# Scores of the block maxima with 128 queries per product instead of 64, in an attention and two-MLP kernel

## The chip, the cores and the metric

The kernel runs on one core of one Trainium2 chip. The metric is the device time of one execution in microseconds (us), where lower is better. Everything stands in float32; the large products of the two MLPs are made from float32r pieces, a high and a low part of each operand, in three products each.

## The reference

A sparse attention over q, k and v of shape (2, 8, 768, 64) is followed by two MLPs over the 1536 tokens of width 512. Cut to what matters here:

```python
block, window = (32, 16)
k_sum = k.reshape(B, H, nb, block, D).max(axis=3)          # 24 block maxima of the keys
v_sum = v.reshape(B, H, nb, block, D).mean(axis=3)
scores_l = scale * np.matmul(q, k.transpose(0, 1, 3, 2))   # kept where |i - j| < 16
scores_s = scale * np.einsum('bhsd,bhnd->bhsn', q, k_sum) + np.log(block)
a = softmax over [masked scores_l, scores_s]
attn = a @ [v, v_sum]
x = relu(x @ w_in) ** 2 @ w_out                            # first MLP, d_ff 2048
y = (P(h) / (Q(h) + 1e-6)) @ w_out, h = x @ w_in           # second MLP, cubic over quadratic
```

Each query has 24 scores against block maxima (`scores_s`). These are what the change makes in another way.

## The kernel before

**Attention.** Two heads share the 128 partitions: features of head h = 0 stand in partitions 0 to 63, those of h = 1 in 64 to 127. There are 8 such head pairs (`NB`), each with 768 queries. Queries go in blocks of `QW` = 64, and a block sees a window of 96 keys (`KW`) and the 24 block maxima (`NBLK`), so 120 columns of scores (`COLS`). A group G is four query blocks (`GU`) of both heads; three groups make a head pair, 24 groups make the attention (`GROUPS`).

For a group, TensorE (PE) does the following, each step in its own function:

- `scores(G)`: 8 products of 64 queries by 96 keys (line 501), then 8 products of the same 64 queries by the 24 maxima (line 510). The stationary operand is q (64 rows by 64 columns), the moving one is keys or maxima. With row half h of the array and column half e, the four products (e, h) lie in four different quarters of the array. The scores of two neighbouring blocks (e = 0, 1) stand one under the other in the 128 partitions of a PSUM bank, and heads have a bank each.
- `turn(G)`: four transposes of the normalised probabilities (line 535).
- `output(G)`: 8 products with the values (line 551), 64 columns wide, over 120 rows.
- for a head pair, once each: `summary(n)` (line 521), 12 products of 32 columns for the means of the values, and `gather(n)` (line 528), one product.
- `keep_busy` (line 590): products over a cleared tile, five in all, before and between the first groups.

A float32 product stands in the trace as two weight loads and two matmuls. So the 8 products of line 510 are x16 there, and the 24 groups give x384.

**Order.** It is written out by hand on each engine. PE's loop over G is: turn(G), scores(G + 4), summary or gather if one is due, output(G). The scores of groups 0, 1 and 2 stand ahead of the loop, as do `summary(0)` and `gather(0)`; round G = 0 has scores(3) and, behind output(0), scores(4). In the last four rounds there are no more scores, and parts of the first hidden products of the MLP (line 565) stand in their place. Then come the two MLPs (lines 565, 633, 650), PE's alone but for short waits.

**Who waits for the scores.** The last product of line 510 raises `s_done`. Then VectorE (DVE) adds the mask and finds the row extreme (`masked`, line 937), ScalarE (ACT) takes the exponential (`exps`, line 715), DVE sums and inverts (`guard`, line 946, `invert`, line 950), GpSimd (POOL) multiplies (`normalise`, line 385), PE turns, ACT copies the turned tile to SBUF (line 741), and PE makes the output. POOL's `spread` (line 368) copies the sums of the values beside the window. At the start, DVE's order is masked(0), masked(1), masked(2), guard(0), invert(0).

Of the kernel before, what the change touches and what calls it, by code (L numbers as in the profile page):

```python
# [28 lines left out]
P = 128  # L29
B, H, S, D = 2, 8, 768, 64  # L30
BLOCK, BAND = 32, 16
PAIRS = H // 2
QW = 64
KW = QW + 2 * BAND
NW = S // QW
NBLK = S // BLOCK
COLS = KW + NBLK
GU = 4
# [39 lines left out]
def done(credits, i):  # L78

    return credits + i + 1  # L80


def build(nc, qT, kT, vw, w1, w2, coef_a, coef_b, out):
# [43 lines left out]
    q, kraw, vwin = [], [], []  # L127
# [6 lines left out]
    ksum = [places[1](f"ksum{r}", [P, NBLK]) for r in range(RING)]  # L134
# [32 lines left out]
    sps, tps, ops, vps = [bank[2:4], bank[4:6]], bank[6], bank[0:2], bank[7]  # L167
# [305 lines left out]
    def _(pe):  # L473
        mm = nc.tensor.matmul
# [4 lines left out]
        def scores(G):  # L479

            n, gi = divmod(G, GPB)
            r = n % RING
            if n == 0 and gi < 2:
                pe.wait_ge(q_first[gi], 16)
            if gi == 0:
                if n > 0:
                    pe.wait_ge(q_in[r], 16 * (n // RING + (r > 0)))
                if n == 0:
                    pe.wait_ge(edges, 1)
                    for part in range(GPB):  # L490
                        pe.wait_ge(k_first[part], 16)
                else:
                    pe.wait_ge(k_in[r], 16 * (n // RING + (r > 0)))
            pe.wait_ge(s_free, done(2, G - 2))

            for j in range(GU // 2):
                for e in range(2):
                    w = GU * gi + 2 * j + e
                    for h in range(2):
                        rows = slice(D * h, D * h + D)  # L500
                        mm(sps[G % 2][h][QW * e:QW * e + QW, j * COLS:j * COLS + KW], q[r][rows, QW * w:QW * w + QW],  # L501
                           kraw[r][rows, QW * w:QW * w + KW], start=True, stop=True)
            if gi == 0:
                pe.wait_ge(ksum_done, GPB * (n + 1))
            for j in range(GU // 2):
                for e in range(2):
                    w = GU * gi + 2 * j + e
                    for h in range(2):
                        rows = slice(D * h, D * h + D)
                        last = mm(sps[G % 2][h][QW * e:QW * e + QW, j * COLS + KW:(j + 1) * COLS],  # L510
                                  q[r][rows, QW * w:QW * w + QW], ksum[r][rows, :], start=True, stop=True)
            last.then_inc(s_done, 1)

        def summary(n):
# [78 lines left out]
        for cols in WARM:  # L593
            keep_busy(cols)
        pe.wait_ge(consts, 4)
        scores(0)
        scores(1)
        keep_busy(P)
        scores(2)
        pe.wait_ge(means_done, 1)  # L600
        summary(0)
# [546 lines left out]
```

## Time and profile before

| | |
|---|---|
| median of 3 runs | 594.79 us (594.13 to 596.59) |
| profiled execution, its time | 592.65 us |
| profiled execution, its span | 590.6 us |
| PE busy | 583.6 us, 99% of the span |
| PE weight loads busy (PEld, beside PE) | 479.7 us, 81% |
| DVE, ACT, POOL busy | 409.2, 290.4, 154.4 us |
| attention | from 0 to about 69 us of the span |

The span is what the hardware profiler saw between the first and the last instruction; the execution's own time is 2.05 us longer. In the rows, PE is the matmul itself and PEld the load of its stationary operand, which runs beside the matmul ahead of it. An idle time in brackets names what ended it. A row of the timeline merges neighbours: its second column is the time from the start of the first to the end of the last. The recorded durations of neighbouring matmuls overlap, since they are pipelined.

### The profile page before, as it was taken

The page shows a single profiled execution, that of the slowest core. Times are in us where ns is not written, and L with a number is a line of the kernel's source. Part 1 is how long each engine was busy: PE and PEld are TensorE (multiplying, and loading weights), DVE is VectorE, ACT ScalarE, POOL GpSimd, SP SyncE. Part 2 cuts the span into 40 slices and gives each one's busy share as a digit, 9 for nine tenths or more (in the row PEclk, how much of TensorE's full clock was granted, in tenths as well). Part 3 has the DMA queues.
Part 4 walks back from the last instruction along what each step waited for, and adds up shares of the span by engine and source line. Part 5 has one row for each costly group of instructions (what it writes and reads, how often), then busy time and mean ns, then how long its engine had stood idle before and what let it go on. Part 6 is the DMA issues. An engine that isn't in the chain of part 4 may idle for free.

```text
span 590.6 us, 10634 instructions
## 1 busy us (share of the span) xinstructions
PE 583.6 (99%) x3770; PEld 479.7 (81%) x3770; DVE 409.2 (69%) x790; ACT 290.4 (49%) x613; POOL 154.4 (26%) x159
## 2 busy tenths in 40 slices
PE   8999999999999999999999999999999999999997
PEld 5888788888888888888888888888888888888885
DVE  6898796673433323456666888888888888888885
ACT  5999410110311011311102887677777767877775
POOL 3779900000400000400000364353332212221221
PEclk9999999999999999999999999999999999999999
DMA  7886550000000000023322200000100000100001
GB/s 231 254 268 192 177 210 0 1 0 1 1 0 0 0 0 0 18 90 107 107 75 103 72 0 1 0 1 0 72 0 0 0 0 0 72 0 1 0 1 71
DMA packets 11618, 31.42 MB, mean 53 GB/s; under 512 B 1600, under 2 KB 2112, under 8 KB 11584
## 3 DMA queue, kind: packets, MB, share of 16 engines
q1 hardware_dynamic: 11296, 30.68, 15.8%
q8 instruction: 24, 0.39, 0.3%
q10 hardware_dynamic: 288, 0.26, 0.1%
q14 instruction: 10, 0.08, 0.0%
HBM read 27.79 MB, written 3.15 MB: 52 GB/s over the span
## 4 chain that ended last, share of the span: by engine, by line
PE 97%; ACT 1%; issue 0%; DVE 0%; POOL 0%; DVEq 0%
PE bank L565 44%; PE bank L633 22%; PE bank L650 22%; PE bank L551 2%; PE bank L535 2%; PE bank L501 2%; PE bank L521 1%; PE bank L510 1%; PE bank L590 1%; ACT prob L715 0%; PE bank L528 0%; POOL prob L385 0%; DVE hlo L1088 0%; POOL vwin L368 0%; ACT habs L815 0%
## 5 line engine op out<-in xcount | busy, mean ns | idle before, releaser
L565 PE MATMUL bank<-xhi,whi 128*128 (+1 forms) x384 | 149.9, 390 | 0.0
L565 PE MATMUL bank<-xhi,wlo 128*128 (+1 forms) x384 | 149.4, 389 | 0.0
L565 PE MATMUL bank<-xlo,whi 128*128 (+1 forms) x384 | 149.4, 389 | 0.0
L732 ACT ACTIVATE hsq<-bank 128x512 f32<-128x512 f32 x48 | 28.8, 600 | 213.2 <-PE bank L565 213.1
L443 POOL TENSOR_TENSOR denom<-denom,habs 128x512 f32<-128x512 f32 (+1 forms) x49 | 65.9, 1345 | 246.2 <-ACT denom L820 246.2
L565 PEld LDWEIGHTS bank<-xhi,wlo 128*128 128x128 f32 x384 | 72.1, 188 | 15.0
L565 PEld LDWEIGHTS bank<-xlo,whi 128*128 128x128 f32 x384 | 72.1, 188 | 14.8
L565 PEld LDWEIGHTS bank<-xhi,whi 128*128 128x128 f32 x384 | 72.1, 188 | 14.8
L650 PE MATMUL bank<-whi,hhi 128*128 128x512 f32 x192 | 75.0, 390 | 0.6 <-DVE hlo L1088 0.6
L1088 DVE TENSOR_TENSOR hlo<-ratio,hhi 128x512 fp32r<-128x512 f32 (+1 forms) x49 | 51.0, 1042 | 34.7 <-ACT hhi L803 34.6
L650 PE MATMUL bank<-whi,hlo 128*128 128x512 f32 x192 | 74.7, 389 | 0.0
L650 PE MATMUL bank<-wlo,hhi 128*128 128x512 f32 x192 | 74.7, 389 | 0.0
L633 PE MATMUL bank<-hhi,whi 128*128 128x512 f32 x192 | 74.7, 389 | 0.0
L633 PE MATMUL bank<-hlo,whi 128*128 128x512 f32 x192 | 74.7, 389 | 0.0
L633 PE MATMUL bank<-hhi,wlo 128*128 128x512 f32 x192 | 74.7, 389 | 0.0
L980 DVE TENSOR_TENSOR hsq<-hsq 128x512 f32<-128x512 f32 x48 | 34.6, 720 | 50.0 <-ACT hsq L732 50.0
L983 DVE TENSOR_SCALAR hhi<-hsq 128x512 fp32r<-128x512 f32 x48 | 21.5, 447 | 62.7 <-PE bank L633 62.5
L433 POOL TENSOR_TENSOR xlo<-xraw,xhi 128x512 fp32r<-128x512 f32 x12 | 19.3, 1626 | 161.6 <-ACT xraw L773 161.6
L815 ACT ACTIVATE habs<-bank 128x512 f32<-128x512 f32 x48 | 28.9, 603 | 52.7 <-PE bank L565 52.7
L650 PEld LDWEIGHTS bank<-whi,hhi 128*128 128x128 f32 x192 | 36.1, 188 | 9.1 <-issue 1.3
L633 PEld LDWEIGHTS bank<-hhi,whi 128*128 128x128 f32 x192 | 36.1, 188 | 7.6
L650 PEld LDWEIGHTS bank<-whi,hlo 128*128 128x128 f32 x192 | 36.0, 188 | 7.6
(80 smaller groups left out, 888.5 us busy)
## 6 DMA issues: line engine op xcount, KB each, us to landing
wraw<-w SPq DMA_DIRECT2D x29, 512.0 KB, 3.4
vwin<-vw SPq DMA_DIRECT2D x16, 288.0 KB, 3.7
out<-osb SPq DMA_DIRECT2D x12, 256.0 KB, 2.1
kraw<-kT SPq DMA_DIRECT2D x7, 384.0 KB, 4.4
q<-qT SPq DMA_DIRECT2D x7, 384.0 KB, 4.2
wraw<-w SPq DMA_DIRECT2D x6, 256.0 KB, 4.8
kraw<-kT SPq DMA_DIRECT2D x2, 128.0 KB, 2.9
q<-qT SPq DMA_DIRECT2D x1, 256.0 KB, 3.9
```

Of the source, the lines that this page charges most:

```text
L433: g.tensor_tensor(xlo[part], xraw[part], xhi[part].bitcast(F32), ALU.subtract).then_inc(ylo_done, 1)
L443: g.tensor_tensor(denom[:, i, cols], denom[:, i, cols], habs[:, i, cols], ALU.mult).then_inc(q_done, 1)
L501: mm(sps[G % 2][h][QW * e:QW * e + QW, j * COLS:j * COLS + KW], q[r][rows, QW * w:QW * w + QW], kraw[r][rows, QW * w:QW * w + KW], start=T ...
L535: last = nc.tensor.transpose(tps[0:COLS, u * P:(u + 1) * P], prob[r][:, u, :], ident[:, :])
L565: last = mm(hps[j % 2][:, :], W[a][:, j, kt * P:(kt + 1) * P], X[b][:, kt, bass.ds(CH * c, CH)], start=kt == 0 and i == 0, stop=kt == KT - ...
L633: last = mm(acc[dt][:, :], W[a][:, j, KT * P + dt * P:KT * P + (dt + 1) * P], HID[b][:, j % 2, :], start=j == 0 and i == 0, stop=j == FT - ...
L650: last = mm(acc[t][:, :], HID[a][:, j % 2, t * P:(t + 1) * P], W[b][:, j, KT * P:], start=j == 0 and i == 0, stop=j == FT - 1 and i == 2)
L732: a.activation(hsq[:, i, :], hps[i][:, :], ACT.Relu).then_inc(h_free, 1)
L815: a.activation(habs[:, i, :], hps[i][:, :], ACT.Abs).then_inc(abs_done, 1)
L980: d.tensor_tensor(hsq[:, i, :], hsq[:, i, :], hsq[:, i, :], ALU.mult).then_inc(sq_done, 1)
L983: d.tensor_scalar(hhi[:, i, :], hsq[:, i, :], 1.0, None, ALU.mult).then_inc(hi_done, 1)
L1088: d.tensor_tensor(hlo[:, i, cols], ratio[:, cols], hhi[:, i, cols].bitcast(F32), ALU.subtract).then_inc(g_ready, 1)
```

## The change

The 8 products of 64 queries against the block maxima become 4 products of 128 queries: two neighbouring blocks, e = 0 and e = 1, are one stationary operand of 128 columns. Their result fills the 128 partitions that the two products filled. The products with the window keys (line 501) stay as they are, since each block has its own window. The `s_done` of the group is raised by the last of the new products.

```diff
             for j in range(GU // 2):
-                for e in range(2):
-                    w = GU * gi + 2 * j + e
-                    for h in range(2):
-                        rows = slice(D * h, D * h + D)
-                        last = mm(sps[G % 2][h][QW * e:QW * e + QW, j * COLS + KW:(j + 1) * COLS],
-                                  q[r][rows, QW * w:QW * w + QW], ksum[r][rows, :], start=True, stop=True)
+                w = GU * gi + 2 * j
+                for h in range(2):
+                    rows = slice(D * h, D * h + D)
+                    last = mm(sps[G % 2][h][:, j * COLS + KW:(j + 1) * COLS],
+                              q[r][rows, QW * w:QW * w + P], ksum[r][rows, :], start=True, stop=True)
             last.then_inc(s_done, 1)
```

PE's order before, ahead of the loop and in round G = 0. A name has its buffer's number; the sizes are those of the result in PSUM, partitions by columns:

```order
L501 MATMUL bank<-kraw_63,q_62 64x96 x8
L510 MATMUL bank<-ksum_74,q_62 64x24 x8
L521 MATMUL bank<-vwin_64,means 32x128 x12
L590 MATMUL bank<-probT_81 128x256
L528 MATMUL bank<-sums,pick 32x128
L590 MATMUL bank<-probT_81 128x256
L535 MATMUL bank<-ident,prob_77 120x128 x4
L501 MATMUL bank<-kraw_66,q_65 64x96 x8
L510 MATMUL bank<-ksum_75,q_65 64x24 x8
L551 MATMUL bank<-probT_81,vwin_64 64x64 x8
```

The same place with the change (lines behind the edit have moved up by one):

```order
L501 MATMUL bank<-kraw_63,q_62 64x96 x8
L509 MATMUL bank<-ksum_74,q_62 128x24 x4
L520 MATMUL bank<-vwin_64,means 32x128 x12
L589 MATMUL bank<-probT_81 128x256
L527 MATMUL bank<-sums,pick 32x128
L589 MATMUL bank<-probT_81 128x256
L534 MATMUL bank<-ident,prob_77 120x128 x4
L501 MATMUL bank<-kraw_66,q_65 64x96 x8
L509 MATMUL bank<-ksum_75,q_65 128x24 x4
L550 MATMUL bank<-probT_81,vwin_64 64x64 x8
```

Nothing has moved to another place: only the shape and the number of the one kind are others, and a product of 64 by 64 is now followed by one of 64 rows by 128 columns. Before, lines 501 and 510 had one shape of stationary operand. The other engines' orders are unchanged.

## Rows read from the trace of the kernel before

**Rows 1.** The page: busy times, and the chain that ended last by engine.

```profile
PE 583.6 (99%) x3770; PEld 479.7 (81%) x3770; DVE 409.2 (69%) x790; ACT 290.4 (49%) x613; POOL 154.4 (26%) x159
PE 97%; ACT 1%; issue 0%; DVE 0%; POOL 0%; DVEq 0%
```

**Rows 2.** Busy time by stretch: rounds 2 to 19, all engines.

```profile
17.08:58.88 41.80, 41.80 (x1101) 34.08 (x1099) 36.84 (x220) 40.90 (x178) 33.30 (x45) 1.00 0.78 242
```

**Rows 3.** Timeline, PE's matmuls, one round (start us, us, engine, line, operation, tiles, shapes, count).

```profile
53.86 0.38 PE L535 MATMUL bank<-ident,prob 128*120 128x128 f32 x2
54.17 0.56 PE L501 MATMUL bank<-kraw,q 64*64 64x96 f32 x16
54.55 0.38 PE L510 MATMUL bank<-ksum,q 64*64 64x24 f32 x16
54.86 0.86 PE L521 MATMUL bank<-vwin,means 96*32 96x128 f32 x24
```

**Rows 4.** Timeline, the weight loads of the same round.

```profile
54.17 0.37 PEld L501 LDWEIGHTS bank<-kraw,q 64*64 64x64 f32 x16 [0.17 <-DVE lowest L937]
54.47 0.35 PEld L510 LDWEIGHTS bank<-ksum,q 64*64 64x64 f32 x16
54.86 0.59 PEld L521 LDWEIGHTS bank<-vwin,means 96*32 96x32 f32 x24
55.65 0.55 PEld L551 LDWEIGHTS bank<-probT,vwin 120*64 120x64 f32 x16 [0.20 <-ACT probT L741]
```

**Rows 5.** Lines 510, 590, 521 and 535, weight loads: duration ns minimum/median/maximum.

```profile
L510 PEld LDWEIGHTS bank<-ksum,q x384: 129/135/228, 5.2 to 57.4; 64*64 64x64 f32 x192
L590 PEld LDWEIGHTS bank<-probT x10: 186/209/337, 1.8 to 10.9; 120*128 120x128 f32 x10
L521 PEld LDWEIGHTS bank<-vwin,means x192: 106/110/110, 9.0 to 55.3; 96*32 96x32 f32 x192
L535 PEld LDWEIGHTS bank<-ident,prob x96: 133/137/140, 11.1 to 66.5; 128*120 128x120 f32 x96
```

**Rows 6.** Timeline in very short windows: one load and two loads of line 590, of line 535, then batches of line 510.

```profile
9.83 0.19 PEld L590 LDWEIGHTS bank<-probT 120*128 120x128 f32 x1 [0.20 <-issue]
...
9.83 0.30 PEld L590 LDWEIGHTS bank<-probT 120*128 120x128 f32 x2 [0.20 <-issue]
...
51.59 0.19 PEld L535 LDWEIGHTS bank<-ident,prob 128*120 128x120 f32 x2
...
54.47 0.15 PEld L510 LDWEIGHTS bank<-ksum,q 64*64 64x64 f32 x4
...
54.55 0.27 PEld L510 LDWEIGHTS bank<-ksum,q 64*64 64x64 f32 x12
```

**Rows 7.** Timeline, PEld of line 551 where neither summary nor gather stands ahead, and PE.

```profile
38.87 0.38 PE L510 MATMUL bank<-ksum,q 64*64 64x24 f32 x16
...
39.23 0.20 PEld L551 LDWEIGHTS bank<-probT,vwin 120*64 120x64 f32 x4
```

**Rows 8.** Timeline of the start, PE, PEld, DVE and POOL.

```profile
5.36 0.58 PE L510 MATMUL bank<-ksum,q 64*64 64x24 f32 x16
...
7.78 0.38 PE L510 MATMUL bank<-ksum,q 64*64 64x24 f32 x16
9.04 0.86 PE L521 MATMUL bank<-vwin,means 96*32 96x128 f32 x24 [0.89 <-issue]
...
11.34 0.60 PE L535 MATMUL bank<-ident,prob 128*120 128x128 f32 x4
...
12.80 0.58 PEld L551 LDWEIGHTS bank<-probT,vwin 120*64 120x64 f32 x16 [0.28 <-ACT probT L741]
...
16.45 0.58 PEld L551 LDWEIGHTS bank<-probT,vwin 120*64 120x64 f32 x16 [0.45 <-ACT probT L741]
...
8.41 0.28 DVE L937 CUSTOM_DVE_ANT_0 prob<-bank,mask 128x120 f32<-128x120 f32 x1 [0.24 <-PE bank L510]
...
9.68 0.99 POOL L385 TENSOR_TENSOR prob<-prob,inverse 128x480 f32<-128x480 f32 x1 [5.29 <-DVE inverse L950]
```

## The prediction

> **What bounds the kernel now.** I read the page first. PE is busy for 99% of the span and makes up 97% of the chain that ended last [rows 1]. But a busy PE need not be a PE at its best, so the question is what one group costs it, and whether another engine would cap or cover a difference. The busy time by stretch, taken over rounds 2 to 19 (18 calls of `scores`, from 17.08 to 58.88 us), has PE at 41.80 of 41.80 us and ACT at 40.90 [rows 2]. So PE sets the pace there, and ACT is only 0.9 us behind it. What makes PE slower in this stretch counts in full. What makes it faster counts for 0.9 us at most, then ACT binds. How near ACT is shows where line 551 follows line 510 directly [rows 7]: its load comes 0.02 us before line 510's end (38.87 + 0.38 = 39.25, against 39.23) and not 0.07 us before as elsewhere (below); it waits 0.05 us for ACT's copy. From 59 us on no scores are left, and the MLPs run on PE alone; what is lost before passes through to the end.
>
> **One round of PE, read closely.** The timeline of the matmuls [rows 3] beside that of the weight loads [rows 4] shows two kinds of passage from one line to the next:
>
> - Same shape, 501 to 510: line 501 ends at 54.17 + 0.56 = 54.73, and line 510's first load starts at 54.47, so 0.26 us before that end. The load hides behind the matmuls ahead.
> - Other shape: 535 to 501, end 53.86 + 0.38 = 54.24, load at 54.17; 510 to 521, end 54.93, load at 54.86; 521 to 551, end 55.72, load at 55.65. Each time the load starts 0.07 us before the end. Nothing is loaded ahead.
>
> All these waits were over long before (DVE's extremes, ACT's copy), so the names in brackets are not the cause: the same 0.07 us stands behind every change of shape.
>
> **The change, part by part.** A product of 64 rows by 128 columns has another shape than line 501's 64 by 64, and the change puts it right behind line 501 in each of the 24 groups.
>
> *Term 1, the new change of shape.* No row shows the passage from 64 by 64 to 64 by 128. Its bounds are the two kinds above: 0.26 us before the end (no cost) or 0.07 us (0.19 us lost per group). I take 0.19, since all three pairs of unlike shapes in these rows behave so. The Trainium skill says the same as a rule ("TensorEngine Tiling (Array Packing)", Key Properties): a change of tiling mode, not only of tile, drains the engine. By it the 0.19 us are due, and the drains that the trace has agree with it; without it this term would be nothing.
>
> *Term 2, wider loads.* Loads last 110 ns for 32 columns (line 521), 135 for 64 (line 510) and at least 186 for 128 (line 590) [rows 5]: 0.8 ns per column over a fixed part. Two loads of line 590 take 0.30 us where one takes 0.19, so they stand 0.11 us apart; line 510's batches stand (0.27 - 0.15) / 2 = 0.06 us apart [rows 6]. Line 510 has 16 loads in four batches of four, one for each quarter of the array. The changed one has 8 loads: with one in each row half, again four batches, now of two. So half the instructions make no fewer batches, and each is twice as wide. From the first batch to the last it is 0.35 - 0.15 = 0.20 us now [rows 4, 6] and 3 x 0.11 = 0.33 us then: 0.13 us more. The last load is longer by 186 - 135 = 51 ns, less some 13 ns for two loads fewer in its batch: 0.04 us more. The other bound is line 535: its loads of 120 columns take 137 ns, and two stand 0.05 us apart [rows 5, 6]. By that row term 2 would be about nothing. I take line 590's, since it too is a float32 product in two passes, while line 535 is a transpose.
>
> The matmuls themselves (24 columns) hide behind the loads, before and after. PSUM gets the same bytes, and `s_done` comes once as before. **Sum: 0.19 + 0.13 + 0.04 = 0.36 us per group.**
>
> *Rounds 2 to 19.* 18 x 0.36 = 6.5 us. In four of them the 0.05 us wait for ACT is used up: less 0.2 us. DVE's `masked` follows 0.36 us later, but its exponentials come most of a round after, so ACT only turns from full to having gaps.
>
> *The start.* Scores of groups 0 and 1 run slower: line 510's stretch takes 0.58 us there against 0.38 later [rows 8], and its loads up to 228 ns [rows 5]. For the first three groups together the bounds are 3 x 0.36 = 1.1 us, and 1.8 us with the first two at double price. I take 1.2, since a later group 1 falls partly into the faster spell. PE has 0.89 us of idle time ahead of line 521 [rows 8] that takes up most of it, but DVE has not: masked(2) starts at 8.41 on line 510's end and moves by 1.2, with it guard(0), invert(0) and POOL's multiply (9.68 + 0.99 + 1.2 = 11.9). The first turn, now at 11.34, waits for that: 0.6 us late. Three more `scores` follow before the output at 16.5 us (3 x 0.36 = 1.1 us), less PE's spare time ahead of the two outputs: the idle 0.28 less 0.04, and 0.45 less the 0.20 that the shape costs [rows 4, 8], together 0.5 us. The start gives 0.6 + 1.1 - 0.5 = 1.2 us.
>
> *Total:* 6.5 - 0.2 + 1.2 = **7.5 us**. The profiled execution took 592.65 us and would take 600.2; the median of the runs shown is 2.1 us above it, and from that I forecast 594.8 + 7.5 = **602.3 us**.
>
> **The rivals.** About 0.5% (3 us) is what a measurement of this kernel tells from no change.
>
> *A. No drain.* Lines 501 and 509 share their row halves, so the new passage might load ahead. For it: no row shows this pair. Against: all unlike pairs drain. Term 1 goes: 18 x 0.17 = 3.1 us, about 0.6 at the start: 598.5 us.
>
> *B. Cheap wide loads,* as line 535's. Only term 1 stays: 18 x 0.19 - 0.2 + 0.5 = 3.7 us: 598.5 us.
>
> *C. Both:* no difference, 594.8 us.
>
> *D. The row halves load one after the other,* eight loads of 0.11 us. Then 0.44 us more per group, 8 us over rounds 2 to 19 and 1 at the start: 611 us. Against it: line 510's four quarters load in one batch [rows 6].
>
> *E. Not slower: PE pays per instruction.* From line 510's first load to the next line's is 0.39 us for 16, 0.024 us each [rows 4]. Were that the price of an instruction, half would save 0.2 us per group, and with no drain 3.5 us over rounds 2 to 19, of which ACT's 40.90 us let 0.9 through [rows 2]; with 0.6 at the start, 593.3 us. It decides if line 509's stretch is shorter than 0.39 us. The Trainium skill has a rule for it ("TensorE: Matmul & The Clock Gate", "Wait — 56ns, not 53.3ns?"): starts never come closer than about 25 ns. By it the change would save some 0.2 us per group; the trace does not agree, since four loads of 0.135 us fit in 0.15 [rows 5, 6], about 5 ns apart, and it is the batches that cost.
>
> **How the numbers follow.** The forecast has 0.72, A 0.08, B 0.04, C 0.06, D 0.04, E 0.06. The range goes from A and B's 598.5 up to 606, the forecast with the start at its upper bound (0.6 more), a drain that is half again as long (2 us) and some spread between runs. Slower by over 0.5%: forecast, D, and A and B in most cases, 0.87. Within 0.5%: the rest of A and B, C, and E in most, 0.11. Faster: 0.02, since ACT caps it.
>
> **What would show it.** Line 509's first load should start 0.07 us before line 501's end, where line 510's starts 0.26 before. Its loads should last about 186 ns and stand in four batches of two, 0.11 us apart. From line 509's first load to the next line's I expect 0.39 + 0.13 + 0.04 = 0.56 us, and the first hidden products of the MLP (58.9 us before) at about 66.4. ACT's busy share in rounds 2 to 19 should fall from 98% to about 85%. A first load 0.26 us ahead, or loads of 137 ns, would prove me wrong by A or B; ACT without gaps and PE waiting on line 741 would mean E.

## The result and the profile after

| | before | with the change |
|---|---|---|
| median | 594.79 us (594.13 to 596.59) | 604.09 us (603.51 to 645.38), 5 runs |
| ratio, 95% interval | | 1.0171 (1.0137 to 1.0206) |
| profiled execution, time and span | 592.65, 590.6 us | 608.64, 606.6 us |
| PE busy | 583.6 us | 600.9 us |

The kernel became slower by 1.7%. The forecast was 602.3 us with a range of 598.5 to 606. The changed kernel spreads far upward: it took 603.5, 603.8, 604.1, 608.6 and 645.4 us. Every ratio in this document leaves out the executions that are over 1.5% slower than the fastest one of the same kernel in the same set, here the one of 645.4 us. The profile that follows is of the execution of 608.64 us.

The page's busy times and chain answer to [rows 1]:

```profile
PE 600.9 (99%) x3578; PEld 492.1 (81%) x3578; DVE 410.0 (68%) x790; ACT 291.0 (48%) x613; POOL 154.8 (26%) x159
...
PE 99%; ACT 0%; DVE 0%; issue 0%; DVEq 0%
```

192 matmul records fewer, as the diff says, and 17.3 us more of PE time. One round of the late part, matmuls and then weight loads, answers to [rows 3, 4] (lines behind the edit are one lower: 534 was 535, 550 was 551):

```profile
59.31 0.56 PE L501 MATMUL bank<-kraw,q 64*64 64x96 f32 x16
59.80 0.63 PE L509 MATMUL bank<-ksum,q 64*128 64x24 f32 x8
60.36 0.69 PE L550 MATMUL bank<-probT,vwin 120*64 120x64 f32 x16
60.97 0.65 PE L534 MATMUL bank<-ident,prob 128*120 128x128 f32 x4
```

```profile
59.30 0.37 PEld L501 LDWEIGHTS bank<-kraw,q 64*64 64x64 f32 x16 [0.17 <-issue]
59.80 0.52 PEld L509 LDWEIGHTS bank<-ksum,q 64*128 64x128 f32 x8
60.35 0.55 PEld L550 LDWEIGHTS bank<-probT,vwin 120*64 120x64 f32 x16
```

Line 501 ends at 59.31 + 0.56 = 59.87, and line 509's first load starts at 59.80: 0.07 us before the end, no longer 0.26. From line 509's first load to the next line's it is 60.35 - 59.80 = 0.55 us; the forecast had 0.56, the kernel before had 0.39. Its loads, in two very short windows, stand in pairs:

```profile
59.80 0.19 PEld L509 LDWEIGHTS bank<-ksum,q 64*128 64x128 f32 x2
...
60.01 0.31 PEld L509 LDWEIGHTS bank<-ksum,q 64*128 64x128 f32 x4
```

Two loads take 0.19 us together and four take 0.31, so the pairs stand 0.12 us apart (forecast 0.11), and a single load takes 189 ns in the median (forecast 186). So the two terms of the price per group are what was written down. Nothing waits here but PE for itself, also at line 550, whose load comes 0.08 us before line 509's end (60.43): the short wait for ACT of [rows 7] is gone.

The surprise stands at the start. PE's matmuls of the first 28 us, beside [rows 8]:

```profile
4.67 0.92 PE L501 MATMUL bank<-kraw,q 64*64 64x96 f32 x16
5.52 1.05 PE L509 MATMUL bank<-ksum,q 64*128 64x24 f32 x8
...
9.05 0.92 PE L501 MATMUL bank<-kraw,q 64*64 64x96 f32 x16
9.89 1.05 PE L509 MATMUL bank<-ksum,q 64*128 64x24 f32 x8
10.88 1.51 PE L520 MATMUL bank<-vwin,means 96*32 96x128 f32 x24
...
25.05 1.12 PE L550 MATMUL bank<-probT,vwin 120*64 120x64 f32 x16
26.10 1.11 PE L534 MATMUL bank<-ident,prob 128*120 128x128 f32 x4
27.14 0.91 PE L501 MATMUL bank<-kraw,q 64*64 64x96 f32 x16
27.98 0.63 PE L509 MATMUL bank<-ksum,q 64*128 64x24 f32 x8
```

Until 28 us PE worked at its slower pace, line 501 in 0.92 and not 0.56 us, line 509 in 1.05 and not 0.63. The moment at which the durations fall is called the rise of the pace below. In the kernel before, it had come by 7.4 us. Round 2 began at 26.10 us, 9.0 later than before (17.1), and the rounds from there to the first hidden product (74.87) took 48.8 against 41.8 us. 9.0 + 7.0 = 16.0 us is the whole difference of the spans (606.6 - 590.6): the rest takes as long as before.

So two things had to be told apart: a fixed price per group, and a rise of the pace whose moment varies.

### The profile page after: what moved, and what is told of

It reads as the page before. It is cut to its first block, busy times and chain, and to the rows that moved or that the text cites. A ratio compares the mean times of both kernels' runs of the same rounds, so it can differ in the third digit from the quotient of the medians.

```text
span 606.6 us, 10250 instructions
## 1 busy us (share of the span) xinstructions
PE 600.9 (99%) x3578; PEld 492.1 (81%) x3578; DVE 410.0 (68%) x790; ACT 291.0 (48%) x613; POOL 154.8 (26%) x159
## 4 chain that ended last, share of the span: by engine, by line
PE 99%; ACT 0%; DVE 0%; issue 0%; DVEq 0%
PE bank L564 43%; PE bank L632 22%; PE bank L649 21%; PE bank L509 3%; PE bank L550 3%; PE bank L534 3%; PE bank L501 2%; PE bank L520 1%; PE bank L589 1%; PE bank L527 0%; DVE hlo L1087 0%; ACT denom L819 0%; ACT habs L814 0%; ACT osb L841 0%; ACT hhi L802 0%
## 5 line engine op out<-in xcount | busy, mean ns | idle before, releaser
L632 PEld LDWEIGHTS bank<-hlo,whi 128*128 128x128 f32 x192 | 36.1, 188 | 7.5
```

The costliest lines, as they stand in the source:

```text
L632: last = mm(acc[dt][:, :], W[a][:, j, KT * P + dt * P:KT * P + (dt + 1) * P], HID[b][:, j % 2, :], start=j == 0 and i == 0, stop=j == FT - ...
```

## The experiments

The kernel before ran beside each set; its medians there were 595.39, 594.35, 595.31 and 595.17 us, its executions between 591.7 and 597.6.

**The changed kernel again, and the kernel before again** (no edit). "The look" in the expectations is the profiled execution of a run.

> The changed kernel once more, for the moment at which TensorE becomes fast. Theory 1 (a fixed cost per group plus a start whose length depends on when the fast pace begins): in rounds past the rise each group costs 0.36 us more than before, line 509's stretch is 0.56 us again, and the total is 593 + 8 to 14 us, the more the later the pace rises. Theory 2 (the start is late only by the 1.2 us of the prediction, and the first look was a stray one): pace rises by 8 us of the span as before, and the time is 602.3 against 594.8.

Measured: 616.38 (the profiled one), 608.65, 599.36 and 599.34 us; ratio 1.0074 (1.0025 to 1.0124), from the two of 599.3 us alone. The pace rose even later in the profiled execution:

```profile
40.43 1.11 PE L534 MATMUL bank<-ident,prob 128*120 128x128 f32 x4
41.47 0.88 PE L501 MATMUL bank<-kraw,q 64*64 64x96 f32 x16
42.28 0.63 PE L509 MATMUL bank<-ksum,q 64*128 64x24 f32 x8
...
80.96 0.48 PE L564 MATMUL bank<-xhi,whi 128*128 128x512 f32 x1
```

Past the rise, line 509's first load again stands 0.07 us before line 501's end, and it is 0.55 us to the next line. The rise was near 42.2 us here and near 28 in the first profile. The first hidden product came at 80.96 us instead of 74.87, so 6.1 us later for a rise 14.2 us later: each microsecond at the slower pace costs 0.43 us. (The spans, 614.5 and 606.6 us, differ by 7.9; the other 1.8 us pass behind PE's last product, when the last results are copied and stored.) From this follows an estimate for the executions at the first run's median: 608.6 - 604.1 = 4.5 us less than the profiled one is a rise 10.5 us earlier, at about 17.5 us. They were not profiled. Neither were the two of 599.3 us (span 597.3 and 597.4), which are 6.6 us above the fastest of the kernel before beside them (592.71). Theory 1 had the mechanism, but its 601 to 607 us were too narrow at both ends; theory 2's single value is far off for the profiled execution.

> The kernel before once more, to see when TensorE becomes fast in it. Its times reach from 592.7 to 597.1 us. Theory 1 (the moment of the rise makes the spread): weight loads of 228 ns end between 6 and 12 us of the span, and a look with a time above 595 has them last longer than the 7 us of the first look, with rounds 2 to 19 as long as before (41.8 us). Theory 2: the rise is at 7 us again whatever the time, and the spread lies in the MLPs.

Measured: median 594.21 us (592.44 to 597.09), ratio 1.0004 (0.9977 to 1.0031). The profiled execution took 592.78 us, with the slow loads over by 6.2 us of the span. It fell to an early execution and so decides nothing about the slower ones of this kernel.

**Only groups 0 to 2 narrow, and only groups 0 to 2 wide.** These split the change by place.

```diff
+            if G < 3:
+                for j in range(GU // 2):
+                    for e in range(2):
+                        w = GU * gi + 2 * j + e
...
+            else:
+                for j in range(GU // 2):
+                    w = GU * gi + 2 * j
...
```

> Groups 0, 1 and 2 keep the 64-query products, groups 3 to 23 have the wide ones. Theory 1: the wide products in the first three groups are what keeps TensorE slow, so the pace rises near 7 us again and only the fixed cost is left: three groups before 17 us less 0.5 us spare (0.6) and 18 x 0.36 less 0.3 (6.2), so 6.8 us over before, 601.6 us. Theory 2: the rise has nothing to do with them; then only their own 0.6 us go, from 602.3 or from what the changed kernel itself shows, 603.5.

Measured: 598.74 us (598.58 to 599.17), ratio 1.0065 (1.0032 to 1.0098). It is 5.4 us below the changed kernel's median, though three groups of 24 were put back, and its four executions lie within 0.6 us. In the profiled one, PE is fast from the second call of `scores` on (here line 511 is the narrow line):

```profile
4.66 0.92 PE L501 MATMUL bank<-kraw,q 64*64 64x96 f32 x16
5.36 0.49 PE L511 MATMUL bank<-ksum,q 64*64 64x24 f32 x16
5.68 0.53 PE L501 MATMUL bank<-kraw,q 64*64 64x96 f32 x16
6.04 0.37 PE L511 MATMUL bank<-ksum,q 64*64 64x24 f32 x16
```

This execution gives the steady price clean of the pace. Its rounds 2 to 19, by stretch as in [rows 2]:

```profile
16.97:64.94 47.97, 47.97 (x958) 38.39 (x955) 37.51 (x219) 41.47 (x179) 34.31 (x47) 1.00 0.67 202
```

47.97 - 41.80 = 6.17 us; the prediction had 6.5 - 0.2 = 6.3. ACT is busy for 41.47 of them, 86% (the prediction said about 85%). The span is 596.7 us, 6.1 above the kernel before, all of it from here. The median is 3 us below what was expected, probably since the medians of the kernel before hold late executions and this kernel had none.

The other way round, `if G >= 3` for the narrow products:

> From the kernel before: only groups 0, 1 and 2 have the wide products. Theory 1 (wide products at the start put off the rise): slow loads last beyond 10 us of the span in most executions, and the time is 597 to 601 us with a wide spread, though the steady rounds have no extra cost. Theory 2 (the start is only longer by its own products, 0.6 to 1.2 us): 595.4 + 1 = 596.5 us, rise by 8 us. Theory 3 (it takes wide products in all groups to hold the pace down): rise later than 7 but before 12 us, about 597.

Measured: 597.41 us (592.37 to 598.11), ratio 1.0028 (1.0001 to 1.0054), ten executions: one of 592.4, one of 594.8, eight from 596.6 to 598.1. Three wide groups of 24 move the median by 3 us beside the 594.35 of the kernel before. Their own price is about 1.1 us (3 x 0.36), and the ratio is only just clear of 1, since both kernels have fast and slower executions. But eight of ten stand at 596.6 us or above here, and four of the 25 beside them. The profiled execution has the rise at 18 us (line 518 is the wide line and stands before this stretch, 511 is the narrow one):

```profile
16.04 0.92 PE L501 MATMUL bank<-kraw,q 64*64 64x96 f32 x16
16.73 0.58 PE L511 MATMUL bank<-ksum,q 64*64 64x24 f32 x16
17.24 0.95 PE L559 MATMUL bank<-probT,vwin 120*64 120x64 f32 x16
18.12 0.56 PE L501 MATMUL bank<-kraw,q 64*64 64x96 f32 x16
18.50 0.38 PE L511 MATMUL bank<-ksum,q 64*64 64x24 f32 x16
```

Theory 1 stands: the wide products of the first three groups put the rise off in most executions. They are not its only cause: a rise at 17.4 us stands below in a kernel without any.

**A change of shape with narrower loads.**

```diff
-                for e in range(2):
-                    w = GU * gi + 2 * j + e
+                for e in range(4):
+                    w = GU * gi + 2 * j
...
-                        last = mm(sps[G % 2][h][QW * e:QW * e + QW, j * COLS + KW:(j + 1) * COLS],
-                                  q[r][rows, QW * w:QW * w + QW], ksum[r][rows, :], start=True, stop=True)
+                        last = mm(sps[G % 2][h][32 * e:32 * e + 32, j * COLS + KW:(j + 1) * COLS],
+                                  q[r][rows, QW * w + 32 * e:QW * w + 32 * e + 32], ksum[r][rows, :],
+                                  start=True, stop=True)
```

> From the kernel before: the maxima in 16 products of 32 queries, so a change of shape behind line 501 but narrower loads. If the change of shape costs its 0.19 us per group: 18 x 0.19 = 3.4, less 0.2, plus 0.6 at the start: 3.8 us over before, 598.6 us; first load of the maxima 0.07 us before the end of line 501. If only wide loads cost: no more than 0.5 us over before, first load 0.26 us ahead. If TensorE pays per instruction: 32 records instead of 16 cost 0.39 us per group more, 7 us and over.

Measured: 602.88 us (602.44 to 606.44), ratio 1.0147 (1.0105 to 1.0189), 4 us over the expectation. The loads of one round:

```profile
50.47 0.37 PEld L501 LDWEIGHTS bank<-kraw,q 64*64 64x64 f32 x16 [0.17 <-issue]
50.96 0.25 PEld L510 LDWEIGHTS bank<-ksum,q 64*32 64x32 f32 x32
51.24 0.59 PEld L522 LDWEIGHTS bank<-vwin,means 96*32 96x32 f32 x24
```

The first load of the maxima comes 0.49 us after line 501's, as in the changed kernel (59.80 - 59.30 = 0.50), and not 0.30 as before (54.47 - 54.17): the drain is there without a wide load. From the maxima's first load to the next line's it is 0.28 us for 32 records of 32 columns, 0.39 for 16 of 64 and 0.55 for 8 of 128. The stretch grows with the columns and falls with the number of instructions. Per group this kernel should cost only 0.77 - 0.69 = 0.08 us more than the one before. What made it slow was something else. Its profiled execution, 606.44 us, has a span 13.9 us above that of the kernel before. First, PE stood still with no semaphore to wait for:

```profile
PE bank L510 <- issue: 2.4, 4, 0.9
PE bank L522 <- issue: 1.3, 1, 1.3
PE bank L552 <- issue: 1.1, 2, 0.9
PE bank L501 <- issue: 0.8, 1, 0.8
```

That is 5.6 us in eight stops between 17 and 72 us, and somewhat more with the work that was no longer overlapped. Second, its pace had risen by 6.5 us, but it fell back twice. Each time PE had stood idle just before, 1.70 us for the values (`vwin`) at the start and 1.34 us in a stop. PE's matmuls at the two places:

```profile
9.75 1.51 PE L522 MATMUL bank<-vwin,means 96*32 96x128 f32 x24 [1.70 <-DMA vwin<-vw]
...
42.82 0.85 PE L522 MATMUL bank<-vwin,means 96*32 96x128 f32 x21 [1.34 <-issue]
43.60 1.12 PE L552 MATMUL bank<-probT,vwin 120*64 120x64 f32 x16
44.65 1.11 PE L536 MATMUL bank<-ident,prob 128*120 128x128 f32 x4
45.69 0.92 PE L501 MATMUL bank<-kraw,q 64*64 64x96 f32 x16
```

By stretch (length, matmul time and count, granted clock, share of the DMA engines, GB/s):

```profile
9.75:16.10 6.35, 6.35 (x82) 0.50 0.75 231
17.00:43.60 26.60, 23.09 (x746) 1.00 0.70 208
43.65:47.00 3.35, 3.35 (x71) 0.50 0.07 27
47.10:64.00 16.90, 15.27 (x470) 1.00 0.66 198
```

The clock granted in both was 0.50, the 1.2 GHz level, and 1.00, the 2.4 GHz level, between and behind them. At 0.50 the transposes took 1.11, line 501 0.92 and the output products 1.12 us: to the hundredth the times of these lines in the first 28 us of the changed kernel. So that start ran at 1.2 GHz too, though the clock column of its page shows nothing of it. The 13.9 us are then 4.1 at the start, where round 2 began at 21.2 instead of 17.1 us, and 9.8 in the rounds behind: 18 x 0.08 = 1.4 for the price, 1.4 at the lower clock (3.35 us at 0.43), and some 7 for the seven stops among them. The drain is shown by the loads; the total of this kernel says nothing about it.

**No change of shape: windows wide as well.** The second block's own window is left out.

```diff
-                for e in range(2):
-                    w = GU * gi + 2 * j + e
...
-                        mm(sps[G % 2][h][QW * e:QW * e + QW, j * COLS:j * COLS + KW], q[r][rows, QW * w:QW * w + QW],
-                           kraw[r][rows, QW * w:QW * w + KW], start=True, stop=True)
+                w = GU * gi + 2 * j
...
+                    mm(sps[G % 2][h][:, j * COLS:j * COLS + KW], q[r][rows, QW * w:QW * w + P],
+                       kraw[r][rows, QW * w:QW * w + KW], start=True, stop=True)
```

> From the changed kernel: line 501 also with 128 queries, both blocks against the window of the first (the second block's own window is left out). No change of shape between windows and maxima. If the drain comes from the change of shape: maxima's first load 0.2 us or more ahead of the end of line 501, 0.19 us per group back, but the windows' batches stand 0.11 instead of 0.08 us apart (0.12 us more), so 0.05 to 0.1 us per group and 1 to 2 us in all less than the changed kernel, about 602. If wide products cannot be loaded ahead of a running one at all: first load still 0.07 us before the end, and 0.1 us per group more than the changed kernel, about 606.

Measured: 609.43 us (602.84 to 645.11), ratio 1.0207 (1.0136 to 1.0277). One round, matmuls and loads (line 500 windows, 508 maxima):

```profile
50.61 0.69 PE L500 MATMUL bank<-kraw,q 64*128 64x96 f32 x8
51.13 0.56 PE L508 MATMUL bank<-ksum,q 64*128 64x24 f32 x8
```

```profile
50.61 0.52 PEld L500 LDWEIGHTS bank<-kraw,q 64*128 64x128 f32 x8 [0.17 <-issue]
51.05 0.53 PEld L508 LDWEIGHTS bank<-ksum,q 64*128 64x128 f32 x8
51.62 0.55 PEld L549 LDWEIGHTS bank<-probT,vwin 120*64 120x64 f32 x16
```

The first wide load of the maxima comes at 51.05, 0.25 us before line 500 ends (51.30): wide loads go ahead of running matmuls where the shape stays. The drain belongs to the change of shape. The scores take 1.01 us from first load to the next line's, 0.04 less than in the changed kernel, a little less than the 0.05 to 0.1 of the expectation. The total missed (602 was expected): in the profiled execution, 607.31 us, the fast pace came only at 27 us. The others were not profiled; 611.55 and 645.11 us suggest a later rise, 602.84 an earlier one.

**What a cheaper line 510 could bring.**

```diff
-                        mm(sps[G % 2][h][QW * e:QW * e + QW, j * COLS:j * COLS + KW], q[r][rows, QW * w:QW * w + QW],
+                        last = mm(sps[G % 2][h][QW * e:QW * e + QW, j * COLS:j * COLS + KW], q[r][rows, QW * w:QW * w + QW],
...
-            for j in range(GU // 2):
+            for j in range(GU // 2 if G < 2 else 0):
```

From group 2 on, the last product of the windows raises `s_done`.

> From the kernel before: the products with the block maxima are left out in groups 2 to 23 (stale scores are used). It asks how much a cheaper line 510 could give at all. If ScalarE caps it as its 40.90 of 41.80 us say: rounds 2 to 19 take 40.9 us or a little less than 41.8, and the time is 1 to 1.5 us below the kernel before. If TensorE's saved 0.3 us per group counted in full: 18 x 0.3 = 5.4 us less, 590 us. A later or an earlier rise can add 2 us either way.

Measured: 593.45 us (591.88 to 593.98), ratio 0.9967 (0.9949 to 0.9984). Rounds 2 to 19:

```profile
19.19:59.89 40.70, 38.77 (x813) 29.14 (x811) 36.54 (x220) 40.28 (x178) 32.92 (x45) 1.00 0.76 237
```

40.70 us instead of 41.80, PE idle for 1.9 of them and ACT busy for 40.28: ACT is the cap. With the products gone altogether, 1.1 us of these rounds and 0.3% of the time is all there was to win, so rival E's gain could not have been told from no change.

**Can fillers bring the rise forward?** Three kinds were tried. First, three fillers of 128x512 in float32 on the cleared tile between the first scores of the changed kernel:

```diff
         scores(0)
+        keep_busy(4 * P)
         scores(1)
-        keep_busy(P)
+        keep_busy(4 * P)
         scores(2)
+        keep_busy(4 * P)
```

> The changed kernel with three fillers of 128x512 behind scores(0), scores(1) and scores(2) in place of the one of 128x128. They add some 2 us of TensorE work at the start. Theory 1 (too little dense work in the first 10 us keeps TensorE slow): the pace rises by 10 us in every execution, the spread shrinks to 1 us, and the time is that of an early rise of the changed kernel, 599.4, plus about 1 us: 600.5. Theory 2 (fillers do nothing for the rise): 604 + 2 = 606 us, with the spread that the changed kernel has (599 to 645).

Measured: 607.17 (the profiled one), 607.40, 620.0 and 641.7 us, median 613.7. PE had work without a gap from 1.8 us on, as in the changed kernel itself, and the pace rose at 18 us. Theory 1 falls. The next trial took one-pass float32r fillers, six of 128x512 ahead of the first group, in both kernels (`idle` is a cleared tile of that type):

```diff
-WARM = (4 * P, 2 * P)
+WARM = 6 * (4 * P,)
...
-            mm(ops[1][:, 0:cols], probT[0][:, 0:P], probT[0][:, 0:cols], start=True, stop=True)
+            mm(ops[1][:, 0:cols], idle[:, 0:P], idle[:, 0:cols], start=True, stop=True)
```

> The changed kernel whose fillers are one-pass float32r products (six of 128x512 ahead of the first group, in place of two float32 ones of 512 and 256 columns). The float32 fillers of the run before did nothing for the rise; the MLPs, which are float32r, have always run at the fast pace. Theory 1 (the kind of work ahead of the first group decides when the pace rises): no weight load of line 509 near 300 ns, fast pace by 6 us of the span, the spread of the times shrinks to about 1 us, and the time is that of the prediction's own sum for an early rise: 592.7 + 7.5 less up to 1 us that a fast start gives, 599.2 to 600.2. Theory 2 (no filler has anything to do with it): 600 to 645 us, median near 604.

> The same fillers in the kernel before. Theory 1: the rise comes by 6 us in every execution, the times lie within 1 us of 592.5, so about 1.5 to 2 us below the median of the kernel before (594.4), and the kernel after with them is 7 us slower than this one. Theory 2: 594.4 with the known spread of 592 to 597.

Measured: 608.71 us (604.51 to 641.87), ratio 1.0178 (1.0137 to 1.022), for the changed kernel, rise at 35 us in the profiled execution of 610.84 us; 594.02 us (592.22 to 596.68), ratio 0.9985 (0.9968 to 1.0002), for the one before, with its rise at 17.4 us in the profiled execution of 596.38 us. This kind of filler does not bring an early rise either. The last pair has data in the fillers, keys by keys: three of 512 columns in the changed kernel, one of 256 in the other, in place of the filler of 128 columns.

```diff
+        def busy_keys():
+            mm(ops[1][:, 0:4 * P], kraw[0][:, BAND:BAND + P], kraw[0][:, BAND:BAND + 4 * P], start=True, stop=True)
...
         scores(0)
+        busy_keys()
         scores(1)
-        keep_busy(P)
+        busy_keys()
         scores(2)
+        busy_keys()
```

> As after_busy (fillers of 128x512 in float32 behind scores(0), (1), (2)), but each filler multiplies keys with keys instead of the cleared tile with itself: the same work with other data. Theory 1 (fillers on zeros do not count as work for the pace, fillers on data do): fast by 10 us in most executions, times of 600 to 603 us (an early rise of the changed kernel, 599.4, and 1 to 3 us for the fillers) and a spread of 2 us. Theory 2 (the pace rises at a moment that no filler here moves): 607 to 642 us as after_busy.

> The kernel before with its filler between scores(1) and scores(2) as keys with keys, 256 columns instead of zeros, 128 columns. It adds 0.3 to 0.6 us there, which the 0.9 us of idle time ahead of line 521 takes up. Theory 1: fewer late rises, all times below 594, median 593. Theory 2: 594.4 and the spread of the kernel before, 592 to 597.

Measured: 607.31, 607.34, 607.34 and 620.6 us, ratio 1.021 (1.0164 to 1.0256), rise at 18 us again; and 593.44 us (592.62 to 596.88), ratio 0.9977 (0.9953 to 1.0001). Theory 1 falls for the third time, and neither variant of the kernel before beats it by more than the uncertainty.

Five of the eight executions with float32 fillers lie within 607.17 and 607.40 us, and the two profiled ones among them rose at 18 us. That is earlier than the 28 and 42 us of the changed kernel's two profiles, but not earlier than the 17.5 us estimated for its median. The times agree with that, by an estimate again: the changed kernel with its rise at 18 us would take 608.6 - 10 x 0.43 = 604.3 us, and the fillers (three of 2.0 us for one of 0.7) add 5.3 us at the slower pace. Work that lasts 5.3 us there costs 5.3 x (1 - 0.43) = 3.0 once the pace has risen, and by this the rest comes later: 607.3 us. So nothing here shows that a filler moved the rise, either way.

The profiled execution of the last kernel took 595.76 us with an early rise (by 6.3 us) and, among others, one long stop of PE:

```profile
PEld bank L535 <- issue: 1.7, 1, 1.7
```

So a late rise (17.4 us in the execution of 596.38 us) and such stops (this one) are two sources of spread in kernels that differ from the one before only in their fillers. In the kernel before itself, both profiled executions were early ones.

## Why the prediction was right, and where it was not

- **Range and sign** were right: slower, 604.1 in 598.5 to 606. That the median is only 1.8 us above the forecast is in part luck: the forecast had no term for a late rise, which was estimated at 17.5 us there. With the rise at 28 us, as in the profiled execution (608.6 us), it would have missed its range.
- **Term 1** (0.19 us, the drain): right, in three kernels with a change of shape and by its absence in the one without. Rival A falls.
- **Term 2** (0.13 + 0.04 us, wider loads): right, 0.55 us for the stretch against 0.56, pairs 0.12 us apart, a load in 189 ns. Rivals B, C and D fall with it: the load of a wide one is not cheap, and both row halves load in one batch.
- **Rounds 2 to 19**: 6.17 us measured against 6.3, in the kernel with a narrow start, where the pace was fast throughout.
- **Rival E**: refuted by 32, 16 and 8 records in 0.28, 0.39 and 0.55 us, and capped by ACT as said. The rule that the prediction named for it (the Trainium skill, "TensorE: Matmul & The Clock Gate", "Wait — 56ns, not 53.3ns?") has 25 ns between starts, by which 32 records would take at least 0.8 us, an estimate from that page's figure; the trace disagrees with its 0.28 us. The bound of 0.9 us for a gain was near: with no products at all it was 1.1 us, since ACT's busy time fell from 40.90 to 40.28 us as well.
- **The start** is the step that failed. "I take 1.2, since a later group 1 falls partly into the faster spell" assumed that the pace rises near 7 us in the changed kernel too. In its two profiled executions it rose at 28 and 42 us, and in the first of them the start cost 9.0 us until round 2 rather than 1.2. The first hidden product came at 74.9 us, not 66.4; in the kernel with a narrow start it came at 64.9. Faster executions of the changed kernel do exist (599.3 us, 6.6 over the fastest of the kernel before, where the sum said 7.5); if their rise was early, which no profile shows, the start cost them some 0.4 us. The medians differ by 9.3 us: 6.2 are the price per group in rounds 2 to 19, the other 3 the start, most of it the later rise. The first part is shown in a trace, the second is the remainder, since the executions at the median were not profiled.
- The Trainium skill has a rule for this too ("TensorE: Matmul & The Clock Gate", "What's actually happening"): the array starts at 1.2 GHz, and sustained activity releases it. The runs agree on the two levels (0.50 and 1.00 granted); that TensorE is busy was not enough here, though: PE was busy for 23.30 of the 23.30 us from 4.7 to 28, at the lower one.
- **Open:** why the wide products of the first groups hold the pace down. Three kinds of fillers, on zeros and on keys, in one pass and in two, brought no early rise; narrow products in place of wide ones did, in the kernel with a narrow start. Whether it is the wide loads or the drains was not told apart. The kernel with 32-query products (drains, narrow loads) was fast by 6.5 us, and the one with wide windows (wide loads, no drain between windows and maxima) only at 27 us. Both speak for the loads, from one profiled execution each.

## What to carry to other kernels

Fewer products are not less work for TensorE. With 24 moving columns the loads set the time, by their columns (0.39 us for 16 loads of 64, 0.55 for 8 of 128). Products of one shape in four quarters of the array load together (four in 0.15 us) and 0.26 us ahead. Before merging products, read in the weight loads whether the new one keeps its neighbour's shape, and count batches times columns. And in a short kernel ask what runs before TensorE's clock rises: in the profiled execution the start cost 9.0 us, and rounds 2 to 19 cost 6.2 at the fast pace.

## What was not expected of the hardware

- TensorE kept its 1.2 GHz level until 28 and 42 us while busy from 1.8 us on, most of it with small products. The moment differs between executions of one program: by 14 us in the two profiled, and by more if it is behind the times of 599.3 to 645.4 us, which was not shown.
- Its clock fell back from 1.00 to 0.50 behind idle times of 1.70 and of 1.34 us, in the kernel with 32-query products.
- The clock column of the profile shows 1.00 at the start of the kernel also where the durations are those of 0.50.
- PE stops for 0.2 to 1.7 us with no semaphore to wait for. The kernel with 32 small records per group had eight such stops, 5.6 us together. The five profiled executions with 64-query products in rounds 2 to 19 had none to three each, and the seven with 128-query products had none. So more and shorter instructions may make the stops likelier. What PE waits for is not shown; the profile's instruction queue (q8) brought 27 packets of 16 KB in the kernel with the eight stops and 24 in the kernel before, and whether a stop is a late packet was not tested.
